# TensorE's attention loop in eight passes of two units instead of four passes of four, with two key buffers and a later wait for phi

### What does this kernel compute?

```python
# attention: 4 batches x 8 heads, 768 tokens, head_dim 64, 8 memory keys per head
for c in range(24):                    # chunks of 32 queries
    k_full = concat([mem_k, k[c*32-16 : c*32+40]])          # up to 64 keys
    s = scale * q_c @ k_full.T
    a = exp(s - max(s)); a /= sum(a) + 1e-9
    out_c = a @ concat([mem_v, v[same window]])
# soft mixture of experts over x (3072 x 512), 8 experts x 4 slots
logits = x @ phi
d = softmax over tokens (logits);  slot_in = d.T @ x
slot_out[e] = relu(slot_in[e] @ w1[e]) @ w2[e]              # F = 1024
y = softmax over slots (logits) @ slot_out
# last layer
out = (s * relu(y @ w_in)**2 + b) @ w_out                   # 3072 x 2048 x 512
```

### What was edited?

The loop over batches with four units in its body becomes a loop over m = 0 to 7 with two units in its body (n = 2m and 2m + 1). What a batch does only at some of its units, which the four-unit body spelled out by position, now stands under branches on m. The loop's head is no longer placed at slot 0 of a fetch block. Queries and keys have two buffers instead of four (NQ), so the loads of units 2 and 3 wait for the scores of units 0 and 1. The buffers of the values begin one expert weight slot (16,384 bytes) into the region, past the two key buffers. The wait for phi, which stood ahead of the scores of unit 0, stands behind them.

```diff
--- before.py
+++ after.py
@@ -49,7 +49,7 @@
     VC = D + 1
     REP = P // SLOTS
     XB = 6
-    NQ, NV = 4, 2
+    NQ, NV = 2, 2
     assert FK == HP and B == EXP // 2 and WIN == 64 and 2 * D == P and SLOTS * 4 == P and NF == 2 and NT == 6
     assert GTOK == 2 * P and v.shape[2] == NCH * VC and QK == S + NCH * STEP + WIN - STEP
 
@@ -103,6 +103,7 @@
 
     a = [region]
     qkT = sb("qkT", [P, NQ, QK], base=a)
+    a[0] = max(a[0], region + 4 * SLOT // 2)
     v_win = sb("v_win", [P, NV, NCH * VC], base=a)
     prob = sb("prob", [P, NT, P], base=a)
     probT = sb("probT", [P, NT, P], base=a)
@@ -233,8 +234,6 @@
             load_qk(1)
             sp.dma_start(phi1[:], phi.rearrange("(f p) s -> p f s", p=P)).then_inc(phi_loaded, 16)
             load_values(1)
-            load_qk(2)
-            load_qk(3)
             sp.dma_start(s_col[:], s_in.unsqueeze(0).to_broadcast([P, 1])).then_inc(const_loaded, 16)
             sp.dma_start(b_col[:], b_in.unsqueeze(0).to_broadcast([P, 1])).then_inc(const_loaded, 16)
             for n in range(UNITS):
@@ -741,58 +740,69 @@
                     last = nc.tensor.transpose(bank[RB][:, t * P:(t + 1) * P], four, ident[:])
                 last.then_inc(combT_made, 1)
 
+            pe.wait_ge(qk_loaded[0], 16)
+            scores(0)
             pe.wait_ge(ident_ready, 4 + NF + GROUPS)
             pe.wait_ge(phi_loaded, 16)
-            pe.wait_ge(qk_loaded[0], 16)
-            scores(0)
-            with nc.Fori(0, B, engines=[pe.engine], head_slot={pe.engine: 0}) as b:
-                for u in range(HP):
-                    n = b * HP + u
-                    prob_transposes(n, 0)
-                    if u < HP - 1:
-                        pe.wait_ge(qk_loaded[u + 1], 16 * b + 16)
-                        prob_transposes(n, 1)
-                        scores(u + 1)
-                    else:
-                        with pe.If(b < B - 1):
-                            pe.wait_ge(qk_loaded[0], 16 * b + 32)
-                        prob_transposes(n, 1)
-                        with pe.If(b < B - 1):
-                            scores(0)
-
-                    loaded = (v_loaded[u % NV], 16 * (n // NV) + 16)
-                    if u == 0:
-                        with pe.If(b == 0):
-                            pe.wait_ge(probT_ready, 2)
-                            pe.wait_ge(v_loaded[0], 16)
-                        with pe.If(b > 0):
-                            x_transposes(n - 1, 5, loaded)
-                    elif u < 3:
-                        with pe.If(b % 2 == 0):
-                            x_transposes(n - 1, u - 1, loaded)
-                        with pe.If(b % 2 == 1):
-                            x_transposes(n - 1, u + 1, loaded)
-                    else:
-                        x_transposes(n - 1, 4, loaded)
-                    if u > 0:
-                        with pe.If(b > 0):
-                            if u == 1:
-                                router_tokens(b - 1)
-                            else:
-                                router_combine(b - 1, u - 2)
-                    values(u, 0)
-                    values(u, 1)
-                    if u == 0:
-                        with pe.If(b > 0):
-                            router_logits(n - 1, b - 1, HP - 1)
-                    else:
-                        router_logits(n - 1, b, u - 1)
-                    if u == 1:
-                        with pe.If(b % 2 == 1):
-                            router_slots(b - 1, 0)
-                        with pe.If(b > 0):
-                            with pe.If(b % 2 == 0):
-                                router_slots(b - 1, 2)
+            with pe.Fori(0, UNITS // 2) as m:
+                n, b = 2 * m, m // 2
+
+                prob_transposes(n, 0)
+                pe.wait_ge(qk_loaded[1], 16 * m + 16)
+                prob_transposes(n, 1)
+                scores(1)
+                with pe.If(m == 0):
+                    pe.wait_ge(probT_ready, 2)
+                    pe.wait_ge(v_loaded[0], 16)
+                loaded = (v_loaded[0], 16 * m + 16)
+                with pe.If(m > 0):
+                    with pe.If(m % 2 == 0):
+                        x_transposes(n - 1, 5, loaded)
+                with pe.If(m % 4 == 1):
+                    x_transposes(n - 1, 1, loaded)
+                with pe.If(m % 4 == 3):
+                    x_transposes(n - 1, 3, loaded)
+                with pe.If(m > 1):
+                    with pe.If(m % 2 == 1):
+                        router_combine(b - 1, 0)
+                values(0, 0)
+                values(0, 1)
+                with pe.If(m > 0):
+                    with pe.If(m % 2 == 0):
+                        router_logits(n - 1, b - 1, 3)
+                with pe.If(m % 2 == 1):
+                    router_logits(n - 1, b, 1)
+
+                n = 2 * m + 1
+                prob_transposes(n, 0)
+                with pe.If(m < UNITS // 2 - 1):
+                    pe.wait_ge(qk_loaded[0], 16 * m + 32)
+                prob_transposes(n, 1)
+                with pe.If(m < UNITS // 2 - 1):
+                    scores(0)
+                loaded = (v_loaded[1], 16 * m + 16)
+                with pe.If(m % 4 == 0):
+                    x_transposes(n - 1, 0, loaded)
+                with pe.If(m % 4 == 2):
+                    x_transposes(n - 1, 2, loaded)
+                with pe.If(m % 2 == 1):
+                    x_transposes(n - 1, 4, loaded)
+                with pe.If(m > 1):
+                    with pe.If(m % 2 == 1):
+                        router_combine(b - 1, 1)
+                    with pe.If(m % 2 == 0):
+                        router_tokens(b - 1)
+                values(1, 0)
+                values(1, 1)
+                with pe.If(m % 2 == 0):
+                    router_logits(n - 1, b, 0)
+                with pe.If(m % 2 == 1):
+                    router_logits(n - 1, b, 2)
+                with pe.If(m % 4 == 2):
+                    router_slots(b - 1, 0)
+                with pe.If(m > 1):
+                    with pe.If(m % 4 == 0):
+                        router_slots(b - 1, 2)
             x_transposes(UNITS - 1, 5, None)
             router_logits(UNITS - 1, B - 1, HP - 1)
```

### Where does the old version spend its time?

The page is one execution under the profiler, slowest core; times in us unless marked ns, Lnnn a source line. Parts: engine busy times, 40 slices in busy tenths (PEclk is TensorE's granted clock), DMA queues, the critical chain, the costliest instruction groups (busy, mean ns, idle before and its releaser), DMA issues.

```text
span 514.9 us, 12052 instructions
## 1 busy us (share of the span) xinstructions
PE 439.3 (85%) x5093; PEld 327.2 (64%) x5093; DVE 262.4 (51%) x484; ACT 188.8 (37%) x350; POOL 24.3 (5%) x29
## 2 busy tenths in 40 slices
PE   1475884786958988469999999999999999999997
PEld 1354663455633333247878888888888888888885
DVE  1343583655852200698656445544644474446453
ACT  0322442433530110645544434434433433443440
POOL 2000000000000000790000000000000000000000
PEclk9987897888995999789999999999999999999999
DMA  8454798677998999500002000100200020002002
GB/s 332 155 214 179 285 417 368 235 277 290 374 430 374 384 430 416 239 0 1 1 2 82 1 0 24 58 0 0 81 0 0 0 81 0 0 0 83 1 1 81
DMA packets 13521, 75.92 MB, mean 147 GB/s; under 512 B 2224, under 2 KB 2224, under 8 KB 9392
## 3 DMA queue, kind: packets, MB, share of 16 engines
q1 hardware_dynamic: 13488, 75.44, 37.0%
HBM read 69.14 MB, written 6.29 MB: 147 GB/s over the span
## 4 chain that ended last, share of the span: by engine, by line
PE 79%; DVE 8%; issue 7%; ACT 3%; DMA 2%; SPq 0%; DVEq 0%; ACTq 0%
PE bank L895 17%; PE bank L896 17%; PE bank L897 17%; PE bank L886 4%; PE bank L665 3%; PE bank L825 3%; PE bank L682 3%; PE bank L674 3%; PE bank L849 3%; PE bank L696 2%; PE bank L726 2%; PE bank L705 2%; DMA phi<-in_phi 2%; DVE sqr L616 1%; DVE wo_lo L625 1%
## 5 line engine op out<-in xcount | busy, mean ns | idle before, releaser
L895 PE MATMUL bank<-wo_hi,g_hi 128*128 128x512 f32 x384 | 152.3, 397 | 8.0 <-DVE g_lo L620 4.6
L896 PE MATMUL bank<-wo_lo,g_hi 128*128 128x512 f32 x384 | 151.7, 395 | 0.0
L897 PE MATMUL bank<-wo_hi,g_lo 128*128 128x512 f32 x384 | 150.7, 393 | 0.0
L616 DVE TENSOR_TENSOR sqr<-relu 128x512 f32<-128x512 f32 x96 | 69.6, 725 | 111.6 <-ACT relu L399 111.6
L399 ACT ACTIVATE relu<-bank 128x512 f32<-128x512 f32 x96 | 57.4, 598 | 160.9 <-PE bank L886 156.6
L895 PEld LDWEIGHTS bank<-wo_hi,g_hi 128*128 128x128 f32 x384 | 72.9, 190 | 26.0 <-issue 9.8
L896 PEld LDWEIGHTS bank<-wo_lo,g_hi 128*128 128x128 f32 x384 | 73.0, 190 | 16.3 <-issue 0.2
L897 PEld LDWEIGHTS bank<-wo_hi,g_lo 128*128 128x128 f32 x384 | 72.9, 190 | 16.0
L620 DVE TENSOR_TENSOR g_lo<-sqr,g_hi 128x512 fp32r<-128x512 f32 x96 | 69.3, 722 | 3.9
L402 ACT ACTIVATE g_hi<-relu 128x512 fp32r<-128x512 f32 x96 | 60.8, 633 | 3.2
L886 PE MATMUL bank<-comb,wh 128*128 (+1 forms) x96 | 38.4, 402 | 3.2 <-DVE wh L598 2.8
(11 more groups left out here) (102 smaller groups left out, 302.2 us busy)
## 6 DMA issues: line engine op xcount, KB each, us to landing
ring<-in_w SPq DMA_DIRECT2D x16, 1024.0 KB, 9.6
qkT<-in_qk SPq DMA_DIRECT2D x16, 876.0 KB, 8.0
v_win<-in_v SPq DMA_DIRECT2D x16, 780.0 KB, 5.0
ring<-in_w SPq DMA_DIRECT2D x5, 2048.0 KB, 12.8
w_first<-in_w SPq DMA_DIRECT2D x3, 2048.0 KB, 21.1
out<-y_out SPq DMA_DIRECT2D x24, 256.0 KB, 2.1
ring<-in_w_in SPq DMA_DIRECT2D x4, 1024.0 KB, 21.4
ring<-in_w_out SPq DMA_DIRECT2D x4, 1024.0 KB, 16.9
```

The lines of the kernel that those rows point to most:

```text
L616: nc.vector.tensor_tensor(sqr[:, f % 2], relu[:, f % 2], relu[:, f % 2], ALU.mult).then_inc(sqr_ready, 1)
L895: nc.tensor.matmul(bank[t][:], g_hi[:, f % 4, cols], wo_hi[:, f], start=(f == 0), stop=False)
L896: nc.tensor.matmul(bank[t][:], g_hi[:, f % 4, cols], wo_lo[:, f], start=False, stop=False)
L897: last = nc.tensor.matmul(bank[t][:], g_lo[:, f % 4, cols], wo_hi[:, f], start=False, stop=(f == KF - 1))
```

### What were the times without the change?

| | |
|---|---|
| time, median of 3 | 517.98 us |
| the profiled execution: time, span | 517.06 us, 514.9 us |
| PE busy over the span | 439.3 us (85%) |
| VectorE, ScalarE busy | 262.4 us, 188.8 us |
| loads per unit: queries and keys, values | 876 KB, 780 KB |
| first weights of the experts, from unit 4 on | 1024 KB per unit |
| instructions fetched (the queue of kind "instruction") | 26 packets, 0.43 MB |
| whole span | 12052 instructions, DMA 75.92 MB |

### What did the forecast say?

PE was taken to bound the attention stage, with waits for instruction fetch stretching some passes. Fetch -21, start -5, branches +4, loads and key buffers +3 sum to -19 us: 518 becomes 499 us, 80% range 488 to 511.

### What happened to the run time?

New time over old: 0.9594, so faster.

| | before | after |
|---|---|---|
| time, median | 517.67 us (516.65 to 519.64, 4 runs) | 496.34 us (494.99 to 498.44, 4 runs) |
| ratio, 95% interval | | 0.9594 [0.9559, 0.963] |
| span of the profiled execution | 514.9 us | 496.3 us |
| instruction packets on PE's queue | 26 | 13 |

What follows compares the result with a forecast made beforehand.

Steps and rivals of the forecast that it cites:

- Fetch, the largest term: PE's unreleased waits in batches 0 and 2 are instruction fetch; the nearly halved body is fetched once, removing 21 us.
- the first softmax: Attention waits that no engine releases, 32.8 us: about 27 us are fetch alone, the rest this softmax.
- a pass of 26 us: Attention loop, batch 3: said to need only 26 us for what took 36 us in batch 0.
- The start, 5 us by itself: Scores of unit 0 start when their own load lands, at an estimated 5 us instead of 10.1: 5 us off.
- Branches, 0.5 us a pass: Attention loop: some twenty branches per pass, put at 0.5 us a pass, add 4 us.
- Loads and two key buffers, 3 us: From unit 4 on, loads need 7.1 us a unit against PE's 6.0; backlog and two key buffers add 3 us.
- The rival: Branches or each back edge still break the fetch: seven back edges at 6.6 us, end near 536 us; slower 0.07.

### Why was the prediction right, and which of its terms were not?

The forecast was 499 us (488 to 511), faster; the kernel takes 496.34 us against 517.67 us. The main cause of the gain is that the halved loop body is fetched once instead of twice.

**Fetch, the largest term: right.** The forecast read PE's waits without a releaser as instruction fetch, in batches 0 and 2 but not in 1 and 3, and said that a body half as long would be fetched once. The instruction packets on PE's queue fell from 26 to 13, with none between 38 and 146 us. The proof is the changed kernel with its two-unit body written out twice per pass: same matmuls and buffers, fewer branches, a longer body, and it took 563.64 us with 47 packets and waits of 9.12, 10.44 and 9.05 us at its back edges. The size was near: the long waits of the kernel before on the chain are 11.8 us in batch 0, 6.62 us at the back edge and 8.95 us in batch 2, together 27.3 us; after the change 8.5 us are left in batch 0. That is 18.8 us removed where 21 were forecast. Two readings behind this term were off. The forecast put what lies in front of unit 0's transposes down to the first softmax, but the softmax had ended at 15.19 us and the last 2.23 us were a wait for code too. And it took batch 3 for a pass of 26 us, where its window stopped at 146 us and the batch goes on to 150.8 us, 28.8 us in all; that batch 3 has no wait for code holds all the same.

The Trainium skill (Runtime: NRT & Kernel Launch, section Instruction fetch mechanics) gives TensorE room for 2048 instructions, refilled in blocks of 16 KiB; the packets' size of about 16 KB agrees. The same section of the Trainium skill says that prefetch is purely sequential and that "there's no instruction cache that benefits from spatial locality"; here the trace shows code that runs again without a new fetch: batches 1 and 3 of the kernel before, and everything behind 38 us in the changed loop, six of its eight passes, ran without a single packet. The measurement decides.

**The start, 5 us by itself: this step failed.** The scores of unit 0 do start 4.5 us earlier (10.07 to 5.54 us), as estimated. But "so 5 us come off" took the head start for time at the end. With phi's wait moved and nothing else, the old loop took 517.97 us, a ratio of 1.0002 [0.9975, 1.003]: the loop's first instruction came only at 16.65 us, so the wait for phi turned into a 6.00 us wait for code. This was to be seen in the trace of before: there the loop's first transposes stood 2.23 us behind the end of the softmax, with nothing to release them. In the new loop, which isn't placed at the head of a fetch block, the transposes start at 10.79 us with phi's wait behind the scores and at 15.21 us with it ahead. Putting phi's wait back there gave 499.89 us against 496.34 us, with intervals that overlap; the values of unit 0 wait for code until 17.10 us with phi behind, and until 19.72 us with phi ahead. The moved wait is worth some 3 us together with the new loop, not resolved from nothing, and nothing without it. That the missing placement is what lets the loop start early wasn't tried alone; the two key loads that were taken out of the start are not the reason, for with four key buffers again the new loop began at 10.73 us.

**Branches, 0.5 us a pass: mis-sized.** No row stood behind this figure. Eight more branches in a pass made the kernel 14.3 us slower, 510.64 us, 0.22 us for each of the 64. The changed kernel against the kernel before says the same in kind: batch 1 took 30.8 us before, 24.1 us without its wait of 6.62 us for code, and takes 26.8 us after, without a wait for code or keys, at a granted clock of 0.97 and 1.00. PE was busy for the same time, 21.76 and 21.95 us, and the short waits without a releaser went from 0.8 to 4.6 us. That is 2.7 us for two passes, 1.35 us a pass; if the six passes of batches 1 to 3 all pay it, an estimate of about 8 us, where 4 us were forecast for all eight. The old body had branches too, 15 in a pass of four units against 23 in a pass of two; in batch 1 the traces record 17 branch instructions before and 50 after. So the 33 more cost 0.08 us each there and not 0.2; the rest presumably runs while PE still works off its queue, which no run here separated. The Trainium skill (Advanced Engine Details and Errata, section Control Flow Timing) has about 108 ns for a compare-and-branch and about 51 ns for a branch that is always taken. By that page an estimate for the 64 added compare-and-branches and the 16 plain branches behind them is 7.7 us. The measured 14.3 us is nearly twice that, and the measurement decides.

**Loads and two key buffers, 3 us: about right in size, for a reason that was too strong.** The forecast set 7.1 us of loads per unit against 6.0 us of PE. The DMA engines are indeed busy for 0.97 to 1.01 of batches 1 to 3. But with the experts' weights loaded later, at 0.67 to 0.69 in batches 1 and 2, the units still took 6.8 us, and the loop ended 4.6 us earlier: PE's own pace in the new loop is not 6.0 us, and the short waits behind its branches make up the difference. Waits for keys are 2.6 us, and four key buffers removed them and still took 506.05 us, since batch 0 needed 43.0 instead of 33.1 us, most of it waits for the longer code and the lower clock of that stretch (0.64).

Why the total came out near all the same, from the stretches between the first transposes of units 0, 4, 8 and 12 and the end of the loop: up to unit 0 the changed kernel is 6.6 us ahead. Long waits for code are 18.8 us fewer. With those waits taken out on both sides, batches 0 to 3 changed by -1.1, +2.7, +2.6 and +2.9 us, together about +7 us, which is what branches, loads and key buffers took back. The forecast had 5, 21 and 7 us for these three. So the whole of what was taken back was right and its split was not (the branches are most of it), and the head start of 6.6 us needed the new loop and the moved wait together: either alone left the first transposes at 16.65 or 15.21 us. It is luck that a fetch term somewhat too large and a start somewhat too small cancelled, and that the mis-sized parts of what was taken back did. These terms are of one execution each, and the granted clock differs between them (0.83 before and 0.89 after in batch 2). With phi's wait ahead and the clock at 1.00 throughout, the new loop took 26.9, 28.6 and 29.5 us for batches 1 to 3, against 26.8, 29.9 and 31.7 us in the changed kernel's trace, so some 3.5 us of batches 2 and 3 may be the clock.

The rival, that branches or each back edge break the fetch, is excluded as far as fetch goes: past 38 us there is no instruction packet in the loop. The branches cost time, but as instructions.

### What carries over to other kernels?

When a loop shows waits without a releaser in some passes and none in others, count the instruction packets in each pass: a body that is too long to stay is fetched again, and here 13 packets fewer went with 21 us less, and 34 more than that with 67 us more. Shortening the body pays until the branches that it needs (about 0.2 us each where eight were added to every pass, less where PE has a queue to hide them) or code that is jumped over eat the gain. Before removing the wait that ends last, look at what ends just behind it: here the code for the next step landed no earlier than the load did.

### What did the runs show that I had not expected?

- A body of two copies, longer than the body of the kernel before, went from fetching in some passes to fetching in all: 47 packets against 26, and 563.64 us against 517.77 us for the kernel before on the same chip.
- Four key buffers, with two more copies of the scores under branches and only 2 packets more (15 against 13), cost 9.9 us in batch 0: three waits without a releaser grew from 7.7 to 13.6 us. That code which is jumped over is paid for in the passes that meet it first is one reading; the branches and loads that came with it weren't taken apart from it.
- PE's granted clock was lower in stretches where PE kept stopping for code: 0.64 from 11 to 54 us in the kernel with four key buffers, where it was busy for 25.60 of 43 us, and 0.83 in batch 2 of the kernel before, with 26.77 us busy of 36, against 1.00 in batch 1 after the change, with 21.95 of 27. In the kernel before, the six transposes behind the 6.62 us wait took 1.54 us, against 0.87 us in the middle of batch 1. So a wait for code can cost somewhat more than its own length. Standing still alone doesn't tell the granted clock: from 0 to 20 us of the kernel before it is 1.00, with PE busy for 4.19 us.
